# Fused attention, routed experts and a gated product: head 0 alone in the prologue with ten unused wide products, x stored in tiles, and logit columns in the values of the last two heads

**Trace summary.** One profiled execution on the slowest core, in us unless ns is written; L12 is line 12 of the kernel. 1 busy time (PEld: TensorE's weight loads), 2 busy tenths in 40 slices (PEclk: granted clock), 3 DMA queues, 4 the chain that ended last, 5 costly groups with the idle time before them and its releaser, 6 DMA issues.

```text
span 870.6 us, 13204 instructions
## 1 busy us (share of the span) xinstructions
PE 823.5 (95%) x5441; PEld 748.6 (86%) x5441; DVE 424.3 (49%) x690; ACT 288.9 (33%) x496; POOL 131.7 (15%) x125
## 2 busy tenths in 40 slices
PE   5799999999999999849999999999999999999996
PEld 4589998999989989749999999978888888888885
DVE  5746676776656763258555555544313111131111
ACT  3123323333323343445555555533213111121111
POOL 6001121211111210023333331000001000010001
PEclk9999999999979999859999999999999999999998
DMA  5212222222241101286767677640001000010001
GB/s 135 55 41 60 60 54 70 61 52 60 59 162 41 34 5 56 78 260 188 221 210 216 216 217 216 196 140 7 0 1 49 1 0 1 1 49 0 1 1 48
DMA packets 57471, 72.36 MB, mean 83 GB/s; under 512 B 17696, under 2 KB 40064, under 8 KB 57280
## 3 DMA queue, kind: packets, MB, share of 16 engines
q1 hardware_dynamic: 54624, 63.89, 24.9%
q0 software_dynamic: 2784, 7.58, 2.9%
HBM read 57.24 MB, written 6.30 MB: 73 GB/s over the span
## 4 chain that ended last, share of the span: by engine, by line
PE 90%; DVE 5%; DMA 2%; issue 2%; POOL 1%; ACT 0%; SPq 0%; POOLq 0%; ACTq 0%; DVEq 0%
PE bank L1287 14%; PE bank L1492 8%; PE bank L1494 8%; PE bank L1493 7%; PE pair L1245 5%; PE pair L1451 3%; PE pair L1453 3%; PE pair L1452 3%; PE first_pair L1271 3%; PE bank L1222 3%; PE first_pair L1273 3%; PE bank L1218 2%; PE first_pair L1512 2%; PE first_pair L1510 2%; PE first_pair L1511 2%; PE bank L1512 2%
## 5 line engine op out<-in xcount | busy, mean ns | idle before, releaser
L1287 PE MATMUL bank<-v_sb,prob 128*128 128x66 f32 x1152 | 145.7, 278 | 0.0
L1287 PEld LDWEIGHTS bank<-v_sb,prob 128*128 128x128 f32 x1152 | 144.6, 198 | 0.1
L891 DVE TENSOR_REDUCE neg_max<-pair 128x1 f32<-128x768 f32 x93 | 88.7, 954 | 73.6 <-PE pair L1245 73.5
L1177 DVE TENSOR_TENSOR g_sb<-bank,a_sb 128x512 f32<-128x512 f32 x36 | 24.9, 692 | 187.3 <-PE bank L1494 187.3
L1492 PE MATMUL bank<-x_hi,wt 128*128 128x512 f32 x288 | 112.1, 389 | 1.6 <-DVE x_lo L1158 1.6
L1494 PE MATMUL bank<-x_hi,wt 128*128 128x512 f32 x288 | 112.0, 389 | 0.0
L1493 PE MATMUL bank<-x_lo,wt 128*128 128x512 f32 x288 | 112.0, 389 | 0.0
L651 ACT ACTIVATE prob<-first_pair 128x384 f32<-128x384 f32 x128 | 59.6, 489 | 137.2 <-PE first_pair L1273 136.3
L958 DVE TENSOR_TENSOR wt<-w_raw,wt 128x2048 fp32r<-128x2048 f32 x41 | 93.6, 2287 | 15.7 <-ACT wt L686 15.7
L686 ACT ACTIVATE wt<-w_raw 128x2048 fp32r<-128x2048 f32 x41 | 78.3, 1909 | 1.7 <-DMA w_raw<-in_moe_w_dram 1.1
L1451 PE MATMUL pair<-ht_hi,wt 128*128 128x240 f32 x256 | 71.3, 279 | 0.0
(11 more groups left out here) (229 smaller groups left out, 1625.1 us busy)
## 6 DMA issues: line engine op xcount, KB each, us to landing
w_raw<-in_moe_w_dram SPq DMA_DIRECT2D x32, 1024.0 KB, 9.0
q_raw<-in_q_dram SPq DMA_DIRECT2D x16, 192.0 KB, 2.4
k_raw<-in_k_dram SPq DMA_DIRECT2D x16, 192.0 KB, 2.5
v_sb<-in_v_dram SPq DMA_DIRECT2D x16, 192.0 KB, 3.0
qb<-qa SPq DMA_DIRECT2D x16, 192.0 KB, 2.6
kc<-kd SPq DMA_DIRECT2D x16, 192.0 KB, 2.6
w_raw<-in_moe_w_a_dram SPq DMA_DIRECT2D x3, 1024.0 KB, 7.1
w_raw<-in_moe_w_b_dram SPq DMA_DIRECT2D x3, 1024.0 KB, 8.7
```

Source lines behind the costliest of these rows:

```text
L891: dve.tensor_reduce(neg_max[n % 2][:, t:t + 1], masked_in(n, t)[:, :, 0:HALF], AX.XY, ALU.max, negate=True).then_inc(mx_done, 1)
L1287: last = pe.matmul(o_tiles[:, t, :], prob[s][:, j, t * P:(t + 1) * P], v_in_sb[u][:, j, :], start=(j == 0 and t == 0), stop=(j == NT - 1), ...
```

**Timings so far.**

| | us |
|---|---|
| median of 3 runs | 874.21 (868.36 to 904.11) |
| the profiled execution | 872.69, of it span 870.6 |
| PE busy, loads of weights busy | 823.5, 748.6 |
| VectorE, ScalarE, GpSimd busy | 424.3, 288.9, 131.7 |
| mean granted clock of TensorE | 0.976 |

**Reference program.**

```python
# attention, B=2, H=8 heads, S=768, D=64, C=16 centroids a head
q_assign = argmax(q_n @ c_n.T); k_assign = argmax(k_n @ c_n.T)
mask = q_assign[:, :, :, None] == k_assign[:, :, None, :]
scores = where(mask, q @ k.T / 8, -1e9)
o = softmax(scores) @ v                     # -> x, 1536 tokens x 512
# experts, E=8, F=1024: each token goes to one expert
logits = x_n @ en.T / tau; e = argmax(logits); gate = softmax(logits)[e]
x = gate * (relu(x @ w1[e]) @ w2[e])
# dense, 1536 x 512 -> 1536 -> 512
out = ((x @ w_a) * (x @ w_b)) @ w_out
```

**Modification.**

1. Prologue. Head 0 goes alone ahead of the others: its low parts are made by VectorE (`split_first`), its four transposes go to four banks (`first_unit`), then its centroid products; head 1 is turned while its one-hot rows are made; head 2 is turned between head 0's masked products. Constants and setup inputs are loaded on ScalarE's queue, and PE waits for the constants alone. The centroids are prepared there; the norms of the expert embeddings move to round 1 and their transposes to the start of round 2. The row of ones moves from 96 to 80 and is written by four DMAs from a tile of ones, so nothing need be cleared: the contraction covers rows 0 to 79 (masked) and 0 to 80 (scores). Masked products of head 1 all move into round 0. Ahead of round 0 stand ten products of 512 columns (`keep_busy`) whose results nothing reads.
2. Rounds 1 to 13: `masked_scores(n, 0)` stands behind `scores_t(r, 3)` instead of ahead of it.
3. Storing x. Batch 0 goes out in six DMAs of 256 KB, one a round in rounds 9 to 14; the first weight chunk is loaded in round 13.
4. Logits. The values tile gets 8 more columns for every head (74 instead of 66). For heads 14 and 15 these hold v times the expert embedding (made in round 13 by `turn_values` and `project_values`, from v loaded a second time in round 12; for other heads nothing reads them), so the product with the probabilities gives their share of the logits. VectorE adds it (`lg_two`, `lg_head`) to what PE made of the other heads, and takes the output of head 15 behind the choice of expert. The transposes, casts and products behind round 15 are gone. In round 15 the steps on x stand one place earlier.

The core of the diff:

```diff
-VW = D + 2
+VW = D + E + 2
+DC = D + E
...
             load(0)
-            sp.dma_start(cst[:, 0:C_LATE], consts[:, 0:C_LATE]).then_inc(setup_in, 16)
             load(1)
...
+            sp.wait_ge(setup_first, 2)
+            for u in range(4):
+                sp.dma_start(kc[u][D + C:D + C + 1, :].rearrange("a (t q) -> a t q", t=NT).bitcast(F32),
+                             ones_r[:].bitcast(F32)).then_inc(ones_in, 16)
+            load(2)
+            load_v(0)
+            operands(0)
+            load_v(1)
+            operands(1)
+            hot_rows(0)
...
+                if r == LAST - 2:
+                    sp.wait_ge(lo_ready, 2 * HEADS)
+                    for i in range(2):
+                        sp.dma_start(q_raw[i][:], v_heads[LAST + i]).then_inc(values_in, 16)
...
-                if r == H + 1:
+                if H + 1 <= r <= H + NT:
                     sp.wait_ge(x_done, H)
-                    store_rows(0, 0, DM)
+                    store_tile(r - H - 1)
+                if r == HEADS - 3:
                     load_expert(0, 0, 0, (0,))
...
+            def keep_busy(times):
+
+                for _ in range(times):
+                    pe.matmul(bank[2][:, :], qa[0][:, 0:P], qa[0][:, 0:512], start=True, stop=True)
...
+            def project_values(i):
+                pe.wait_ge(ve_free, 2 * i + 1)
+                for a in range(3):
+                    at = 3 * P + 2 * E + 2 * E * a
+                    last = pe.matmul(t0[:, at:at + 2 * E], x_t[i][:, a, :], en_two[:, i, :], start=True, stop=True,
+                                     skip_group_check=True)
+                last.then_inc(ve_full, 1)
...
+            unit0(2, 4, 0)
+            unit1("max", 0)
+            unit0(2, 4, 1)
+            keep_busy(6)
+            unit0(1, 5)
+            keep_busy(2)
+            unit0(1, 6)
+            keep_busy(2)
...
-                for n in masked(r): masked_scores(n, 0)
                 scores_t(r, 3)
+                for n in masked(r): masked_scores(n, 0)
...
-            for half in range(2):
-                for i in range(3):
-                    last = pe.transpose(x_turned[half][:, i * P:(i + 1) * P], x_tok[:, NT + 3 * half + i, DM - P:DM], ident)
-                last.then_inc(xt_full, 1)
...
+            link(dve.tensor_tensor(lg_head[:], o_tiles[:, :, D:DC], weight[:, :, None].to_broadcast([P, NT, E]), ALU.mult))
+            link(dve.tensor_tensor(lg_all[:, NT:TT, :], lg_all[:, NT:TT, :], lg_head[:], ALU.add))
```

More of the change, by code:

```diff
@@ L372, in operand_bank @@
                 return bank[3], second_full, second_free, 0
-            return t0, t0_full, t0_free, 7 * (n - (n > 1))
+            return t0, t0_full, t0_free, 7 * n - 11 if n else -4
+        first_banks = [bank[0], bank[1], bank[2], pair[:, 0, :]]
         def early_tile(r, place):
@@ L391, in valid @@
             return 0 <= n < HEADS
+        LAST = HEADS - 2
         block = whole.enter_context(nc.Block())
@@ new lines, in _ @@
+            one_hot(0)
+            mask_rows(0)
+            find_keys(0)
+            for t in range(NT):
+                row_max(0, t)
+            logits_maxed(1)
+            one_hot(1)
+            mask_rows(1)
+            find_keys(1)
+            high_parts(3)
+            logits_maxed(2)
+            one_hot(2)
+            row_max(1, 0)
+            row_max(1, 1)
+            mask_rows(2)
+            row_max(1, 2)
+            row_max(1, 3)
+            find_keys(2)
+            sum_v(0)
@@ L988, in _ @@
+            row_max(1, 4)
+            row_max(1, 5)
+            row_max(2, 0)
+            unit0_odd(3, 1)
+            row_max(2, 1)
+            row_max(2, 2)
+            unit0_odd(3, 3)
+            row_max(2, 3)
+            high_parts(4)
+            row_max(2, 4)
+            logits_maxed(3)
+            one_hot(3)
+            token_major(0)
+            for r in range(1, HEADS):
                 for n in masked(r): mask_rows(n)
-                if r >= 1 and valid(r + 1): row_max(r + 1, 5)
@@ L1342, in _ @@
-            for r in range(HEADS):
+            first_unit(0)
+            first_unit(1)
+            centroids_turned()
+            first_unit(2)
+            first_unit(3)
+            unit0(0, 4)
+            for unit in range(4):
+                unit0(1, unit)
+            unit0(0, 5)
+            unit0(0, 6)
+            unit0(1, 4)
+            masked_scores(0, 0)
+            masked_scores(0, 1)
+            for unit in range(4):
+                unit0(2, unit)
+                masked_scores(0, 2 + unit)
@@ new lines, in _ @@
+            scores_t(0, 3)
+            masked_scores(1, 3)
+            times_v(0, 2)
+            masked_scores(1, 4)
+            unit0(3, 0)
+            masked_scores(1, 5)
+            scores_t(0, 4)
+            masked_scores(2, 0)
+            unit0(3, 1)
+            unit1("max", 1)
+            masked_scores(2, 1)
+            unit0(3, 2)
+            unit1("mean", 0)
+            times_v(0, 3)
+            masked_scores(2, 2)
+            unit0(3, 3)
+            scores_t(0, 5)
+            masked_scores(2, 3)
```

431 lines of the change are left out of this document (264 added, 167 removed).

**Forecast.** TensorE was taken as the bound, busy 18.48 of 18.58 us in a full round. Terms -5.6 - 4.6 - 6.7 + 0 + 3.0 + 1.0 - 5.0 + 0.7 = -17.2, from 872.69 to 855; range 845 to 867.

**After the run.** Faster: a run takes 1.1% less time than it did.

The changed kernel takes 0.989 of the time before, 95% interval 0.9852 to 0.9928: about 9.6 us less than 868.84, the median of 20 runs before. I forecast 855, and "faster by over 2%" had the largest chance, 0.54; the gain is half of that, so it came out within 2% (0.42). My yardstick was part of this: 874.21 was the median of three runs, one of them at 904.11, and twenty give 868.84. A gain of over 2% would now need 851.5, and the fastest run of the changed kernel took 853.05.

A forecast was written before the change was run, and what follows sets the result against it.

The forecast's parts named there:

- Start: Prologue up to the first scores: these at 38.2 us instead of 43.84, -5.6, ends -3 and -9.
- Round 0: First attention round: 26.3 us instead of 30.86 if the clock is full, -4.6.
- chain of maxima: Round 0: eleven masked products and reduces of heads 1 and 2, alternating on two banks, 1.62 us each, 17.8 in all.
- rival of the chain of maxima: Rounds 0 and 1: PE's waits for maxima keep or make the clock low, 881 us, slower than before; chance 0.04.
- Round 10: Smaller x stores and later weights remove the wait for head 12's one-hot rows and the half clock: -6.7, ends 0 and -6.7.
- 74 columns: Products with v, 74 columns instead of 66: weight load sets the pace, 0, other end +15 us.
- Values times experts: Round 13: added transposes and fp32 products, 2.3 us, plus 0 to 1.5 us of possible PE waits; charged +3.0.
- Expert setup: Rounds 1 and 2: eight small VectorE steps and four transposes moved there, +1.0, between 0 and 2.
- Behind attention: From attention's end to the expert choice: 1.25 us instead of 6.27, -5.0; later chunks meeting the gather charged +0.7, ends 0 and 3.5.
- what is late next: Behind attention: head 15's store and weight chunks go about 2 us later, the earlier gather meets more of their 3 MB; +0.7.
- the losses: Charges in rounds 1 and 13, left out for the range's lower end of 846: +1.0 and +3.0.
- the shorter queue: Start: first scores at 34.5 us by the chain behind the last maximum, instead of 38.2 by PE's own queue.

The follow-up runs named there:

- one store: Changed kernel with batch 0's x stored as one 1.5 MB DMA behind round 9, first weight chunk behind it, as before; ratio 0.9872.

**Why the prediction was half right.**

Where the clock held, the forecast fits: the profiled run with one store has a span of 854.8 and takes 856.65 us, and eight of the changed kernel's own 21 runs in both sets lie between 853.05 and 856.71. The likelier group lies at 863 to 871. The ratio of 0.989, 859 us, lies between the two, so that it came near the forecast is in part luck. Step by step:

- **Start**, -5.6: it came -6.5 (37.32, and 36.7 to 38.8 over all kernels with wide products). Right. The wide products cost 2.0 us of start (35.31 without), and their 0.43 us each was near: six take 2.91 at half clock.
- **Round 0**, -4.6 to 26.3 us: 25.98 with the clock held. The chain of maxima was priced to 0.3 us. "I take it that the clock is full within a few us of the first scores" was right as well: the wide loads are at full rate from 35.61 on. In four of the eleven profiles with wide products the first scores still run at half rate, and the clock is full within 5 us.
- **The failed step** is the one after it, that the clock, once full, stays so. I had it as the rival of the chain of maxima, with waits of 0.8 to 1.3 us at three places (1.00, 1.44 and 0.44 they are), and gave it 0.04. In the profile the clock fell at 52.5 us, behind these waits, and stayed at half for 37.6 us. Its place and mechanism are what the high group's profiles show. Its price was wrong as well: I put the fall on top of a round 0 at half clock throughout, 881; behind a round 0 that is full up to 52.5 us it costs 16.0, and 855 + 16.0 = 871 is the profiled 871.46. The argument against it, that at half clock the waits close and dense work brings the clock back, is true, but it took 37 us.
- The Trainium skill, TensorE: Matmul & The Clock Gate, in its section "Part 1: The HAM clock gate", warns that idle gaps between bursts bring the half rate back. The high group agrees, the run with one store (the same gaps, no fall) and the fall at 61 us (no wait shown for 7 to 9 us) do not: the gaps raise the odds, and are neither needed nor enough.
- **Round 10**, -6.7: -6.66. Right in size for this profile. 4.4 of it are a fall of the clock behind the wait of 2.28 us. With 74 columns in the kernel before the round costs 5.2 us over its neighbour, so 6.7 is the upper of two executions. With one store in the changed order only 1.3 us are to be had.
- **74 columns**, 0: 0, by a kernel of its own.
- **Values times experts**, +3.0: +2.3 in round 13 and +0.8 in round 15. **Expert setup**, +1.0: round 1 has 19.01 with the clock held, +0.4.
- **Behind attention**, -5.0 + 0.7: the logits came 5.2 us earlier, but the first expert product only 2.8. The gather took 7.5 us to land, and I had named 4 as the point from which I am wrong. The charge of 0.7 should have stood near 2.2 (5.0 less 2.8). With 3 MB under way the DMA engines are busy throughout (share 1.10 at 376 to 380 us), and the gather took 3.7 us longer. The Trainium skill, DMA: Bandwidth & Descriptors, section "Queues, rings and completion order", has an engine take turns between queues. I let that speak for a small charge; taking turns does not say how long a gather lasts beside the chunks, and 7.5 us is what it took. And in the three kernels that held chunks back there is no gain either, since the weights are late next. My question "what is late next" stopped one transfer short.

Summed with what was measured and the clock held: -6.5 - 4.9 - 6.7 + 0 + 3.2 + 0.4 - 2.8 = -17.3; forecast was -17.2. The sum was right, in part because the misses cancel: 0.9 and 0.3 us more gained than forecast at the start and in round 0, and a charge in round 1 that came 0.6 us smaller, against 1.5 us less gained behind attention and 0.2 more paid in rounds 13 to 15. Two things put the largest chance on the wrong side. A clock that holds in two executions of five was taken for the rule. And the -17.2 was taken off a profiled execution of 872.69 us, in which rounds 0 and 10 were 2.0 and 1.5 us longer than in the second profile of that kernel, and which lies 3.9 us above the median of 20 runs. Against 868.84 even the lower group, 853.05 to 856.71, is 1.4 to 1.8% faster, within 2%. The lower end of the range does not come out of its terms either: 855.5 less 4.0 for the losses and 3.7 for the shorter queue (38.2 to 34.5) is 848, not 846.

**What to carry to other kernels.**

- Filler products that nobody reads can be worth their time where a dense stage starts at half clock, and again in TensorE's waits behind it. Here it was ten ahead of round 0 and 18 in its waits. The changed kernel with the 18 takes 856 to 858 us in 10 of 11 runs, against 8 of 21 at 853 to 857 without; that is the version to keep of those tried (0.988 and 0.9855 of the kernel before). It gives up some 2 us of the best time (855.87 against 853.05 at the lowest).
- Before forecasting a ratio, take the time before from enough runs: three runs and one profile stood 4 to 5 us above the median of twenty here.
- Where run times come in groups, take apart the profile of one of each before explaining a median, and read the clock from the length of twelve weight loads, not from the column alone.
- A transfer that is made earlier meets others. Holding these back only pays if nobody waits for them next; sum the path up to the end, not to the first product.

**What was not expected of the hardware.**

- Equal waits, unequal clock: 0.99, 1.44, 0.44 and 0.61 us of idle time within 12 us left the clock full in one execution; 1.00, 1.44 and 0.44 were followed by 37.6 us at half clock in another, 0.99 and 1.43 by 34 us in a third.
- A fall with no wait shown for 7 to 9 us ahead of it (at about 61 us, two profiles), which lasts some 17 us instead of the 34 to 38 of the others. Nothing that ran here tells why.
- A TensorE with hardly any idle time (0.2 us) ran 37 us at half clock before it was given the full one, where the experts' start of before had it back after 6.
- The first gather landed 3.8 us after issue in the kernel before, 3.7 with two chunks held, and 7.5 with three chunks of 1 MB under way.
